# Pair averages and x splits moved to GpSimd, next scores one place later, first gate product begun on two pairs

**Profiler page.** One profiled execution on the slowest core, in us unless ns is written; L12 is line 12 of the kernel. 1 busy time (PEld: TensorE's weight loads), 2 busy tenths in 40 slices (PEclk: granted clock), 3 DMA queues, 4 the chain that ended last, 5 costly groups with the idle time before them and its releaser, 6 DMA issues.

```text
span 981.7 us, 20376 instructions
## 1 busy us (share of the span) xinstructions
PE 952.8 (97%) x7912; PEld 889.7 (91%) x7912; DVE 549.7 (56%) x1171; ACT 247.0 (25%) x631; POOL 134.1 (14%) x151
## 2 busy tenths in 40 slices
PE   5899999899998999999999999999999999999998
PEld 3799999799997999999999999999999999999997
DVE  8777666566665666666564554444444444444443
ACT  3444222222221322222223541111111111111111
POOL 5576010010100101000013850000000000000000
PEclk9999999999999999999999999999999999999999
DMA  8465221221211211312105530010010100100000
GB/s 257 138 189 160 81 70 49 66 68 48 85 57 41 92 49 40 102 58 76 48 13 174 163 119 2 1 65 1 0 64 0 43 21 0 64 0 0 32 0 33
DMA packets 31735, 63.07 MB, mean 64 GB/s; under 512 B 2992, under 2 KB 14256, under 8 KB 31664
## 3 DMA queue, kind: packets, MB, share of 16 engines
q1 hardware_dynamic: 31664, 62.02, 20.0%
HBM read 52.57 MB, written 9.44 MB: 63 GB/s over the span
## 4 chain that ended last, share of the span: by engine, by line
PE 90%; DVE 3%; DMA 2%; issue 2%; POOL 2%; ACT 1%; SPq 0%; DVEq 0%; ACTq 0%; POOLq 0%
PE ps L975 50%; PE ps L1012 20%; PE ps L995 14%; PE ps L930 2%; DMA w_raw<-w 2%; PE ps L878 1%; POOL w_lo L428 1%; PE ps L886 1%; PE ps L938 1%; PE ps L916 1%; DMA qk<-qk 0%; DVE h_lo L806 0%; DVE qk_d_early L646 0%; DVE turned_alone L712 0%; DVE turned_one L712 0%
## 5 line engine op out<-in xcount | busy, mean ns | idle before, releaser
L975 PE MATMUL ps<-x_hi,w_hi 128*128 128x288 f32 x768 | 234.3, 305 | 0.7 <-DVE gated L816 0.2
L975 PE MATMUL ps<-x_lo,w_hi 128*128 128x288 f32 x768 | 228.7, 298 | 0.0
L975 PE MATMUL ps<-x_hi,w_lo 128*128 128x288 f32 x768 | 227.6, 296 | 0.0
L552 ACT CAST h_hi<-hidden 128x288 fp32r<-128x288 f32 (+1 forms) x192 | 90.9, 473 | 405.6 <-DVE hidden L843 332.0
L806 DVE TENSOR_TENSOR h_lo<-hidden,h_hi 128x288 fp32r<-128x288 f32 (+1 forms) x192 | 112.2, 585 | 70.0 <-ACT h_hi L552 66.8
L975 PEld LDWEIGHTS ps<-x_hi,w_hi 128*128 128x128 f32 x768 | 146.0, 190 | 4.8 <-issue 1.1
L841 DVE TENSOR_SCALAR gated<-ps,alpha_sb 128x384 f32<-128x384 f32 x96 | 59.3, 617 | 159.5 <-PE ps L975 159.5
L975 PEld LDWEIGHTS ps<-x_hi,w_lo 128*128 128x128 f32 x768 | 146.4, 191 | 0.0
L975 PEld LDWEIGHTS ps<-x_lo,w_hi 128*128 128x128 f32 x768 | 146.4, 191 | 0.0
L995 PE MATMUL ps<-h_hi,w_hi 128*128 128x288 f32 x384 | 115.6, 301 | 0.1
L1012 PE MATMUL ps<-w_lo,h_hi 128*128 128x512 f32 x288 | 113.2, 393 | 0.0
(11 more groups left out here) (123 smaller groups left out, 1423.1 us busy)
## 6 DMA issues: line engine op xcount, KB each, us to landing
w_raw<-w SPq DMA_DIRECT2D x68, 256.0 KB, 2.7
qk<-qk SPq DMA_DIRECT2D x30, 436.0 KB, 3.5
vsrc_one<-vsrc SPq DMA_DIRECT2D x29, 288.0 KB
vwin<-vwin SPq DMA_DIRECT2D x30, 192.0 KB, 2.3
y_t<-y_sb SPq DMA_DIRECT2D x8, 576.0 KB, 3.4
x_raw<-y_t SPq DMA_DIRECT2D x6, 768.0 KB, 5.6
out<-y_sb SPq DMA_DIRECT2D x5, 768.0 KB, 4.1
qk_early<-qk SPq DMA_DIRECT2D x2, 436.0 KB, 6.1
```

The costliest lines, as they stand in the source:

```text
L552: nc.scalar.copy(h_hi[r][:, 0:width], hidden[r][:, 0:width]).then_inc(h_hi_ready, 1)
L975: mm = nc.tensor.matmul(out_ps, w[:, piece, 128 * k:128 * k + 128], x_parts[low][:, k, :], start=(k == 0 and n == 0), stop=(k == KC - 1 an ...
```

**Old kernel.**

| what | value |
| --- | --- |
| time, median of 3 runs | 984.84 us (984.21 to 985.62) |
| profiled execution: time, span | 983.52 us, 981.7 us |
| TensorE (PE) busy | 952.8 us, 97% |
| VectorE (DVE), ScalarE (ACT), GpSimd (POOL) busy | 56%, 25%, 14% |
| TensorE clock granted over the span | 0.997 of full speed |
| first gate product starts | 34.80 us |
| one average of v on VectorE / one `x_lo` on VectorE | 1.16 / 0.44 us |
| one `w_lo` of 128x512 on GpSimd | 1.27 us |

**Reference program.**

```python
# attention: a banded part and a part on tokens averaged by 4
q_d, k_d, v_d = (a.reshape(B, H, S // 4, 4, D).mean(axis=3) for a in (q, k, v))
out_up = np.repeat(sm_attn(q_d, k_d, v_d), 4, axis=2)
scores = np.where(abs(pos[:, None] - pos[None, :]) < 4, scale * q @ k.T, -1e9)
x = out_up + softmax(scores) @ v            # then (B, S, H * D)
# layer 1, hidden 1536
g = x @ w_gate
x = (g / (1 + exp(-g)) * (x @ w_val)) @ w_out
# layer 2, hidden 2048
h = x @ w_in
out = (max(h, 0) + alpha * min(h, 0)) @ w_out2
```

**Modification.** Of block 0, the averages of v of pairs 2 and 3 and the `x_lo` of pairs 0 to 2 go from VectorE to GpSimd, the average as two additions. VectorE's order there is rearranged. The first six matmuls of the very first gate product run before the outputs of pair 3, once the `x_lo` of pairs 0 and 1 are there; the PSUM banks of pairs 0 and 3 are swapped for that. In every later block's attention, the scores of its first pair stand at place 1 of the block instead of place 0, with what follows from them. Inside the loop, the first gate product gets a branch on the turn.

```diff
--- before.py
+++ after.py
@@ -58,6 +58,8 @@
 POOL_PIECES = 2
 EARLY_PIECES = 6
 EARLY_HI = 14
+EARLY_K = 2
+POOL_AVERAGES = 2
 BANK = 512
 STEPS1 = NB * C1
 TB2 = 384
@@ -66,6 +68,11 @@
 TT = TB2 // 128
 
 
+def scored_at(k):
+
+    return 0 if k else 1
+
+
 def act_pieces(k):
 
     return min(EARLY_PIECES + SLOT * k, P1)
@@ -92,7 +99,7 @@
         y2_ps = [[bank(m) for m in banks] for banks in ((6, 7, 2), (0, 1, 3))]
 
 
-        first_banks = ((6, 7), (0, 1), (2, 3), (4, 5))
+        first_banks = ((4, 5), (0, 1), (2, 3), (6, 7))
         scores_ps = (first_banks, ((6, 7),) * PAIRS)
 
 
@@ -218,6 +225,9 @@
         vsrc_in = [sem(f"vsrc_in{r}") for r in range(PAIRS)]
         qk_averaged = sem("qk_averaged")
         v_averaged = sem("v_averaged")
+        v_halved = sem("v_halved")
+        v_averaged_pool = sem("v_averaged_pool")
+        x_lo_early = sem("x_lo_early")
         turned_zeroed = sem("turned_zeroed")
         scores_ready = sem("scores_ready")
         masked = sem("masked")
@@ -452,10 +462,28 @@
 
             for j in range(POOL_PIECES):
                 split_piece(j)
-            for k in range(PAIRS):
-                normalise(k, k, 0)
-            for j in range(POOL_PIECES, EARLY_PIECES):
-                split_rest(j)
+            def average_v(k):
+
+                pool.wait_ge(vsrc_in[k], 16)
+                v = vsrc_sb[0][k]
+                nc.gpsimd.tensor_tensor(v[:, :, :, 0:2], v[:, :, :, 0:2], v[:, :, :, 2:4], ALU.add).then_inc(v_halved, 1)
+                pool.wait_ge(v_halved, k - POOL_AVERAGES + 1)
+                nc.gpsimd.tensor_tensor(v_d[0][k][:, :, :], v[:, :, :, 0], v[:, :, :, 1], ALU.add).then_inc(v_averaged_pool, 1)
+
+            def split_x_lo(k):
+                pool.wait_ge(x_hi_ready, k + 1)
+                nc.gpsimd.tensor_tensor(x_lo[0][:, k, :], x_f32[0][k][:, :], x_hi[0][:, k, :].bitcast(F32), ALU.subtract).then_inc(x_lo_early, 1)
+
+            normalise(0, 0, 0)
+            normalise(1, 1, 0)
+            average_v(2)
+            normalise(2, 2, 0)
+            normalise(3, 3, 0)
+            average_v(3)
+            split_rest(2)
+            for k in range(PAIRS - 1):
+                split_x_lo(k)
+                split_rest(3 + k)
             for k in range(PAIRS):
                 first, end = act_pieces(k), act_pieces(k + 1)
                 for j in range(first, min(first + 2, end)):
@@ -554,7 +582,7 @@
             def attention(a, half, p):
 
                 k, at = divmod(p, SLOT)
-                if at == 1:
+                if at == scored_at(k) + 1:
                     local_exponentials(a, k, 1)
                     down_exponentials(a, k, 1)
                 if at == 5:
@@ -716,6 +744,8 @@
                 q = PAIRS * a + k
                 dve.wait_ge(att_ready, q + 1)
                 o = att_ps(mode, k)
+                if not mode and k:
+                    dve.wait_ge(x_added, k)
                 nc.vector.tensor_scalar(up[:, :], o[:, DOWN_O:DOWN_O + HQ], 1.0 / FACTOR, None, ALU.mult).then_inc(up_ready, 1)
                 dve.wait_ge(up_ready, q + 1)
                 nc.vector.tensor_tensor(x_f32[mode][k][:, :].rearrange("p (s f) -> p s f", f=FACTOR), o[:, 0:TB].rearrange("p (s f) -> p s f", f=FACTOR),
@@ -756,23 +786,20 @@
             local_maxima(0, 3, 0, 0)
             down_maxima(0, 3, 0)
             reciprocals(0, 2, 0)
-            average_v(0, 0)
             turn_local(0, 1, 0)
             reciprocals(0, 3, 0)
+            average_v(0, 0)
+            turn_local(0, 2, 0)
             average_v(0, 1)
             add_up(0, 0, 0)
-            turn_local(0, 2, 0)
-            average_v(0, 2)
-            split_x_lo(0, 0, 0, 0)
+            turn_local(0, 3, 0)
             add_up(0, 1, 0)
-            turn_local(0, 3, 0)
-            average_v(0, 3)
-            split_x_lo(1, 0, 1, 0)
             add_up(0, 2, 0)
-            average_qk(1, 0)
-            split_x_lo(2, 0, 2, 0)
             add_up(0, 3, 0)
             split_x_lo(3, 0, 3, 0)
+            average_qk(1, 0)
+            dve.sem_inc(v_averaged, PAIRS - POOL_AVERAGES)
+            dve.sem_inc(x_lo_ready, PAIRS - 1)
             dve.wait_ge(consts_ready, 2)
             dve.sem_inc(y13_copied, 4)
             dve.sem_inc(gated_ready, 1)
@@ -781,10 +808,10 @@
             def attention(a, half, p, next_too):
 
                 k, at = divmod(p, SLOT)
-                if at == 0:
+                if at == scored_at(k):
                     local_maxima(a, k, half, 1)
                     down_maxima(a, k, 1)
-                if at == 2:
+                if at == scored_at(k) + 2:
                     reciprocals(a, k, 1)
                 if at == 3:
                     average_v(a, k)
@@ -930,7 +957,10 @@
                         nc.tensor.matmul(o[rows, t * TQ:(t + 1) * TQ].rearrange("p (i q) -> p i q", q=GQ), vwin_sb[mode][k][:, t, rows],
                                          turned[mode][k][:, e * TILES + t, :, 0:GQ], start=True, stop=True)
                 pe.wait_ge(down_copied, q + 1)
-                pe.wait_ge(v_averaged, q + 1)
+                if mode or k < POOL_AVERAGES:
+                    pe.wait_ge(v_averaged, q + 1)
+                else:
+                    pe.wait_ge(v_averaged_pool, k - POOL_AVERAGES + 1)
                 for c in range(2):
                     for e in range(2):
                         rows = slice(HEAD * e, HEAD * e + HEAD)
@@ -939,6 +969,16 @@
                                                 down_t[mode][k][:, at:at + HQ], start=(c == 0), stop=(c == 1))
                 last.then_inc(att_ready, 1)
 
+
+            PARTS = ((w_hi, 0), (w_hi, 1), (w_lo, 0))
+
+            def products(out_ps, piece, x_parts, first=0, end=KC):
+
+                for k in range(first, end):
+                    for n, (w, low) in enumerate(PARTS):
+                        mm = nc.tensor.matmul(out_ps, w[:, piece, 128 * k:128 * k + 128], x_parts[low][:, k, :],
+                                              start=(k == 0 and n == 0), stop=(k == KC - 1 and n == len(PARTS) - 1))
+                return mm
 
             pe.wait_ge(ident_bf_ready, 1)
             pe.wait_ge(consts_ready, 2)
@@ -952,12 +992,17 @@
             pair_outputs(0, 1, 0)
             transpose_down(0, 3, 0)
             pair_outputs(0, 2, 0)
+            pe.wait_ge(w_ready, 1)
+            for k in range(EARLY_K):
+                pe.wait_ge(x_hi_ready, k + 1)
+                pe.wait_ge(x_lo_early, k + 1)
+                products(gate_ps, 0, (x_hi[0], x_lo[0]), k, k + 1)
             pair_outputs(0, 3, 0)
 
             def attention(a, half, p):
 
                 k, at = divmod(p, SLOT)
-                if at == 0:
+                if at == scored_at(k):
                     pair_scores(a, k, half, 1)
                 if at == 5:
                     transpose_down(a, k, 1)
@@ -965,16 +1010,7 @@
                     pair_outputs(a, k, 1)
 
             pe.sem_inc(h_used, 2)
-
-            PARTS = ((w_hi, 0), (w_hi, 1), (w_lo, 0))
-
-            def products(out_ps, piece, x_parts):
-
-                for k in range(KC):
-                    for n, (w, low) in enumerate(PARTS):
-                        mm = nc.tensor.matmul(out_ps, w[:, piece, 128 * k:128 * k + 128], x_parts[low][:, k, :],
-                                              start=(k == 0 and n == 0), stop=(k == KC - 1 and n == len(PARTS) - 1))
-                return mm
+            pe.wait_ge(x_lo_early, PAIRS - 1)
 
             def wait_for_x(j):
                 pe.wait_ge(x_hi_ready, KC * j + KC)
@@ -1027,7 +1063,12 @@
                     if p % 3 == 0:
                         pe.wait_ge(gated_ready, s + 1)
                         pe.wait_ge(w_ready, 3 * c + 1)
-                        products(gate_ps, 3 * c, (x_hi[half], x_lo[half])).then_inc(gate_ready, 1)
+                        if p or half or isinstance(i, int):
+                            products(gate_ps, 3 * c, (x_hi[half], x_lo[half])).then_inc(gate_ready, 1)
+                        else:
+                            with pe.If(i > 0):
+                                products(gate_ps, 0, (x_hi[0], x_lo[0]), 0, EARLY_K)
+                            products(gate_ps, 0, (x_hi[0], x_lo[0]), EARLY_K, KC).then_inc(gate_ready, 1)
                     if p % 3 == 1:
                         pe.wait_ge(hidden_ready, s + 1)
                         pe.wait_ge(w_ready, 3 * c + 2)
```

**Effect.** The kernel now needs 0.54% less time.

The changed kernel takes 979.85 us (978.32 to 980.39, 5 runs) against 984.5 us (984.21 to 985.62, 5 runs): a ratio of 0.9946 (95% interval 0.9933 to 0.9960), 4.7 us faster. The profiled execution took 979.95 us, its span is 978.1 us.

What follows compares the result with a forecast made beforehand. From 34.80 us on TensorE, 97% busy, was taken to set the time. 984.8 us less 5.5 at the jumps plus 1 at the start gave 980.3 us, range 976.3 to 984.4.

Steps and rivals of the forecast that it cites:

- The two places: Where TensorE's work counts: the two jumps back of the first layer's loop, and the start.
- both terms: 5.5 us saved at the two jumps back, about 1 us lost at the start.
- The start: Block 0 up to the first gate product: last `x_lo` 0.8 us later, next scores not yet done; about 1 us lost.
- the jumps: Two jumps back of the first layer's loop: 1.3 to 3.7 us saved at each, 3 to 7 in all.
- second stall: TensorE's 2.33 us stand among the local scores after the jump: expected to fall to 0 to 1 us.
- The clock: Gate and value products behind the jump: 4.56 us instead of 3.1, costing 1.4 us; expected mostly to hold after the change.
- The jumps' sum: Saving over both jumps back of the first layer's loop: 3 to 7 us, entered as 5.5.
- The steps: Start: VectorE's turns wait for outputs, early matmuls hold up pair 3, last `x_lo` near 35.6 us, 0.8 us behind 34.80.
- The scores of block 0: At the start: the next scores, 1.5 us, not yet done at the last `x_lo`; counted within the 1 us loss.
- the prediction's way to a slower time: Branch behind the jump empties the instruction queue: no stall saved, 0.5 us more per turn, start loses 2 us: 988 us.
- The reason given: Behind the jump, 96 tiny instructions outrun delivery, causing the 2.33 us; a gate product in front lets delivery get ahead.

**Why the prediction was right.**

The prediction was 980.3 us (976.3 to 984.4), faster with 0.74; the changed kernel takes 979.85 us against 984.5 us, a ratio of 0.9946. The two places and the sign of both terms were right. That the time fits to 0.5 us is in part luck: the two traces account for 6.0 us gained and 2.6 us lost, 3.4 us, where 5.5 less 1 were forecast and the medians lie 4.65 us apart. The start was mis-sized by 1.6 us, and half a microsecond more at the jumps and about 1 us of scatter between runs made up for it.

**The main cause of the gain is the second stall of TensorE behind each of the two jumps back of the first layer's loop.** TensorE stands 1.3 to 2.0 us at a jump whatever is done (1.54 before, 1.74 after, at the first). Before, it then got through its first 64 instructions, small score matmuls, in 0.7 us and stood another 2.33 us until the next block of instructions came. With a gate product of 1.6 us in front of the scores that stall is 0.33 us. Compared by the same output product in both traces, the jumps gave 3.01 and 2.94 us: 2.0 us each by the shorter stall, the rest mostly by the clock. Moving the scores alone took the kernel from 984.5 to 979.7 us.

**The clock.** The prediction had 1.4 us a jump for a lost clock and expected it to hold. From 170 to 182 us the profile grants 0.86 of full speed before and 1.00 after; the missing 0.14 of 12 us is 1.7 us of work. Windows of the kernel before and then of the changed one (busy us, count, clock, DMA share, GB/s):

```profile
170.00:182.00 12.00, 8.04 (x95) 0.86 0.04 15
```

```profile
170.00:182.00 12.00, 9.93 (x129) 1.00 0.08 20
```

It fell from 2.4 to 1.2 GHz after the engine had stood 1.54 us, worked 0.7 us and stood 2.33 us, and stayed up with one pause of 1.74 us and one of 0.33 us. The first pause alone does not always leave it up: in the trace of the kernel before with 80 idle instructions ahead of the loop, which has no second stall, the clock from 150 to 200 us was 0.97, as in the kernel before, and that jump saved 2.2 us where the next saved 3.3.

**The jumps' sum** was put at 3 to 7 us, 5.5 in the sum; measured 6.0.

**The start** is the term that was mis-sized: a loss of 1 us was forecast, 2.6 us were measured at the last output product ahead of the first jump. The steps were right: the last `x_lo` ended at 35.7 us, forecast near 35.6. But TensorE began only at 36.40 us, 0.7 us behind it, part of that a branch taken on the first turn, and so 1.6 us later than before (34.80), where 0.8 had been forecast. And the clock rose at 43.2 instead of 39.7 us: the six early matmuls, in two groups with a gap of 1.05 us and a stand of 2.41 us behind them, did not bring it up. From the start of the remaining work that is 6.8 us at half speed against 4.9 before; 1.9 us more cost about 0.9 us, an estimate, which the forecast had inside its 1 us without a size. The rest, 0.4 of 2.9 us at the first output product, is the scores now behind the start (1.35 us) less what the six matmuls saved (0.8 to 1.4 us). With the start alone the kernel took 986.74 us, ratio 1.0027 (1.0015 to 1.0039). What costs there is above all VectorE's new order, in which two transposes wait 1.00 and 0.79 us for outputs that wait for averages put later: with early matmuls and branch gone the kernel took 979.39 us, with the old order as well 976.66 us.

**The scores of block 0** (they now come behind its first gate product too) were priced at the 1.5 us that they take. Moved alone they lost 1.95 us there: they had run in an idle time of TensorE, and pair 0 now also comes late for GpSimd and pair 1, for which TensorE waits up to 1.0 us. With block 0's first pair left at its old places the kernel took 976.63 us against 979.7.

**The branch right behind the jump**, the prediction's way to a slower time, did not empty anything: put into the kernel with the scores moved it took 980.94 against 979.7 us, with overlapping intervals, and no new stall stood behind it. On the first turn it cost about 0.4 us.

**The reason given was half right.** The prediction said that 96 tiny instructions outrun their delivery and that full-size ones in front let it get ahead. What decides is where a 16 KB block of instructions ends. With 80 idle instructions put ahead of the loop, and nothing moved, the kernel before took 976.88 us instead of 984 (ratio 0.9934, 0.9922 to 0.9947), its scores still right behind the jump: no second stall. With 48 of them in the kernel with the scores moved, the block ended 14 instructions behind the jump, the stall was back (1.53 us, inside the gate product), and the time was 984.06 us, ratio 1.0000. The changed kernel is faster because a block's end lay among the scores, and it had more work in front of that end, not because the scores are small. The Trainium skill, "Runtime: NRT & Kernel Launch", section "Instruction fetch mechanics", says that instructions stream in blocks of 16 KiB, 256 instructions each, prefetched in order, and that a taken branch to a target outside the blocks at hand forces a fetch before it can go on. The traces agree: in the kernel before one packet of 0.02 MB moves while the jump is under way (between 170 and 171 us), the next only behind it, 2.3 to 2.8 us ahead of the end of the stall, and shifting by 80 does away with the stall.

**Why only this loop.** The DMA view also bears on why the second layer's two jumps do not stall. A turn of the first layer's loop, 177 to 317 us, brings 14 instruction packets (the kernel before, DMA view); from 690 to 845 us, across both jumps of the second layer's loop, there is not one:

```profile
q8 instruction: 14, 0.23, 0.7%
```

```profile
DMA packets 1856, 3.15 MB, mean 20 GB/s; under 512 B 64, under 2 KB 1088, under 8 KB 1856
## 3 DMA queue, kind: packets, MB, share of 16 engines
q1 hardware_dynamic: 1856, 3.15, 6.1%
```

And the jump itself takes TensorE's sequencer 3.5 us in the first loop and 0.22 us in the second (nanoseconds: min, median, max; the shortest is the end of the loop, where it goes on without a jump). In the first loop it begins at 169.2 us, while TensorE still has matmuls to run until 171.7, so that only the last 1.5 us show as a stand:

```profile
L265 PEldq COMPARE_BRANCH  x3: 79/3517/3540, 169.2 to 449.6; - x3
```

```profile
L272 PEldq COMPARE_BRANCH  x3: 76/221/223, 705.9 to 972.3; - x3
```

A turn of the first loop is 1472 matmuls and as many weight loads, one of the second about 670 of each. The Trainium skill, "Runtime: NRT & Kernel Launch", section "Instruction fetch mechanics", gives TensorE room for 2048 instructions; by that figure, an estimate, the first loop's 2944 would not fit and the second's 1340 would. The traces agree in that the first loop loads its instructions anew in each turn and the second does not. That the body's length is what decides was not tried; a first loop of one block a turn would tell.

**What to carry to other kernels.**

Where an engine stands behind a loop's jump with "issue" as the releaser, look at the DMA view for instruction packets and count the instructions from the jump to the stall in two builds: if the count shrinks by what was added ahead of the loop, the stall sits at a block's edge, and shifting the loop is the cheapest cure tried here (984.0 to 976.9 us for 80 idle instructions; 48 in another version cost 4.4 us). Any edit ahead of a long loop moves this edge, so the effect of a small change is to be tried with the loop shifted as well, or a gain of 0.7% is credited to the wrong line. When work is taken off a busy engine, keep what others wait for at the front of its order: here the same offload was worth 2.7 us less with two averages put behind the turns.

**What was not expected of the hardware.**

A back jump of TensorE's long loop took 3.5 us in the sequencer (3.4 to 3.8 us in seven versions) and stopped the engine for 1.3 to 2.0 us in every version; where there was a second stall, TensorE went on 2.6 to 3.1 us after the first matmul behind the jump, and this hung little on what was run between. A sum of two adjacent adds on GpSimd in place of one reduction on VectorE took 1.04 and 0.65 us for one pair's v, and an `x_lo` there 0.80 us against 0.44 us on VectorE.
